# Attention in fp32 halves: the products with v cut at query 288 instead of 256

## The chip, the core and the metric

The program runs on one core of one Trainium2 chip. A core has five engines that run side by side and tell each other by semaphores when something is ready: PE (TensorE, matrix products), DVE (VectorE), ACT (ScalarE), POOL (GpSimd), and SP (SyncE), which here only starts transfers. The metric is the device time of one execution in microseconds (us), lower is better.

## The reference, cut to what matters

```python
def _attn_ref(q, k, v, f):                # 4 x 8 heads, 576 queries and keys, 64 values each
    scores = scale * np.matmul(q, k.transpose(0, 1, 3, 2))
    cum = np.cumsum(np.log(np.clip(f, 0.0001, 1.0)), axis=-1)
    decay = cum[:, :, :, None] - cum[:, :, None, :]
    scores = np.where(causal, -1000000000.0, scores + decay)
    attn = np.exp(scores - np.max(scores, axis=-1, keepdims=True))
    attn = attn / (np.sum(attn, axis=-1, keepdims=True) + 1e-09)
    return np.matmul(attn, v)

x = attn_out.transpose(0, 2, 1, 3).reshape(2304, 512)
h = x @ w_in;   x = np.maximum(0.01 * h, h) @ w_out          # 512 -> 2048 -> 512
h = x @ w2_in;  ...softmax, layer norm...;  out = ln @ w2_out  # 512 -> 1024 -> 512
```

The mask is causal: query t needs keys 0 to t only. The change is in the last line of the attention, `attn @ v`.

## The kernel before

Everything runs in fp32 accuracy out of pairs of rounded halves: a number is kept as a high part and a low part (fp32r), and a product is taken as two or three products of parts. The 32 heads are worked off in 16 pairs (`hp`), the first and the last written out and the 14 between in a loop whose body is the same for every pair; each head is cut into QB = 5 query blocks of 128 (the last has 64), so a pair has ten steps, k = 0 to 9. A step handles one query block i = k % 5, and its work is spread over the engines as follows.

- PE, `scores(k + 4)`: queries times keys for the block four steps ahead, i.e. 128, 256, 384, 512 or 576 keys wide (the 576 as two products of 288 in two banks), in two passes (`k_hh`, `k_ll`, lines 1087 and 1091) with the mask added in bf16 between them (line 1090).
- DVE, `decay(k + 4)` (line 876): adds the decay and takes the row's minimum of the negated scores (`negmax`), written to `sc`.
- ACT, `exp(k + 4)` (line 673): the exponential with its row sum, followed by a short read of the sum.
- PE, `turn(k)` (line 1104): transposes the block's exponentials, i + 1 squares, into bank 4 or 5. It waits until `lower(k - 2)` has freed that bank (`pt_lo`).
- ACT, `upper(k)` (line 682): the high half of the turned block into `pth`. DVE, `lower(k)` (line 882): the low half into `ptl`.
- PE, `weigh(hp, hh, half, j)` (line 1128): the products with v for key block j, one with `pth` and one with `ptl`, summed in bank 6 (first part of the queries) or 7 (second part). The queries are cut in two parts by `PV_COLS`. A key block j only meets queries from 128 j on, so the products narrow as j grows.
- ACT, `copy_low` (line 691): copies the lower 64 partitions of the sum to `o_low`. DVE, `combine` (line 894): adds the upper 64 to it and stores the head's output in `xT`, and frees the bank (`o_done`).
- POOL, `split_v` and `split_qk` (lines 536 to 555): cuts q, k and v of coming heads into halves. `split_v` waits until the head that used the same buffer has finished its products with v (`pv_done`). Over the last eight pairs POOL also has pieces of the normalisation and splitting of the first chunk of x (lines 564 to 579), one piece a pair.

The order on each engine is written out by hand, and every engine works strictly in that order. On PE, a step is `scores`, then the products with v due in it, then `turn`. The first part of a head's products is done in the step i = 1 of the next head (`EARLY_STEP`), called the early block here; the second part is done in the steps i = 3 (key blocks 0, 1, 2: the late block) and i = 4 (key blocks 3, 4). On DVE, `combine` of the second part stands in the step i = 1 of the head after, between `decay` and `lower`, and `combine` of the first part in the step i = 2. The late block writes bank 7, so its first product waits for the `combine` of the second part of the head before. On ACT, `copy_low` of the first part stands in step i = 1, of the second part in step i = 4.

After attention come the two dense layers of the first block in chunks of 384 tokens (lines 1146 to 1215) and those of the second in 18 tiles; the last pair's steps already hold the first two products of them (`hidden`), which need weights that POOL splits after its attention work.

Of the kernel before, what the change touches and what calls it, by code (L numbers as in the profile page):

```python
# [23 lines left out]
P = 128  # L24
# [12 lines left out]
def mlp_attention_kernel(nc, qkT, v, f, w_in, w_out, w2_in, w2_out, g_ln, ident_in, out):  # L37
    HEADS, S, D = v.shape
# [3 lines left out]
    QB = -(-S // P)  # L42
    LAST = S - (QB - 1) * P
    SP_ = QB * P
    HALF = S // 2
# [22 lines left out]
    with ctx:  # L68
# [106 lines left out]
        def sem(name):  # L175
            return ctx.enter_context(nc.semaphore(name))
# [28 lines left out]
        pt_lo = sem("pt_lo")  # L205
# [96 lines left out]
        SPLIT_PAIR = NORM_PAIR + KD  # L302
        assert SPLIT_PAIR + KD <= PAIRS

        PV_COLS = ((0, 2 * P), (2 * P, S))

        def turned_view(k, i):

# [341 lines left out]
        def _(act):  # L650
# [33 lines left out]
            def copy_low(hp, hh, half):  # L684
# [3 lines left out]
                if not (isinstance(g, int) and g == 0):  # L688
                    act.wait_ge(o_done, 2 * g + half - 1)
                q0, q1 = PV_COLS[half]  # L690
                nc.scalar.activation(o_low[:, q0:q1], bank[D:P, 6 + half, 0:q1 - q0], ACT.Copy).then_inc(o_low_done, 1)
# [135 lines left out]
        def _(dve):  # L827
# [57 lines left out]
            def offset(hp):  # L885

                return (hp % PPB) * TOK + (hp // PPB) * S

            def combine(hp, hh, half):

                g = 2 * hp + hh
                dve.wait_ge(o_low_done, 2 * g + half + 1)
                q0, q1 = PV_COLS[half]
                nc.vector.tensor_tensor(xflat[D * hh:D * hh + D, bass.ds(offset(hp) + q0, q1 - q0)],
# [170 lines left out]
        def _(pe):  # L1065
# [41 lines left out]

            EARLY_KEYS = -(-PV_COLS[0][1] // P)
            EARLY_STEP = 1
# [3 lines left out]
            def weigh(hp, hh, half, j):  # L1113

                g = 2 * hp + hh
                q0, q1 = PV_COLS[half]
                if j == 0:
                    pe.wait_ge(pt_lo, QB * g + (2 if half == 0 else QB))
                    if half == 0:
                        pe.wait_ge(v_lo, g + 1)  # L1120
                    if isinstance(g, int) and g == 0:
                        pe.wait_ge(first_dec, 2)
                    if not (isinstance(g, int) and g == 0):
                        pe.wait_ge(o_done, 2 * g + half - 1)
                last_key = (q1 - 1) // P
                a0 = max(q0, P * j)
                for t in (pth, ptl):
                    last = mm(bank[:, 6 + half, a0 - q0:q1 - q0], v_hl[hh][:, j, :], t[hh][:, j, a0:q1],  # L1128
                              start=(j == 0 and t is pth), stop=(j == last_key and t is ptl))
                if j == last_key:  # L1130
                    last.then_inc(pv_done, 1)
# [17 lines left out]
            def late_half(hp, k, first):  # L1149

                for j in LATE_HALF[k % QB]:
                    if k >= QB:
                        weigh(hp, 0, 1, j)
                    elif not first:
                        weigh(hp - 1, 1, 1, j)

            def early_half(hp, k, first):

                if k % QB == EARLY_STEP:
                    for j in range(EARLY_KEYS):  # L1160
                        if k >= QB:
                            weigh(hp, 0, 0, j)
                        elif not first:
                            weigh(hp - 1, 1, 0, j)
# [158 lines left out]
```

## Time and profile before

| | us |
|---|---|
| median of 3 runs | 829.66 (828.95 to 830.02) |
| the profiled execution, its own time | 829.14 |
| its span, first to last instruction | 827.3 |
| attention, about | 0 to 229 |
| granted TensorE clock, mean | 0.996 |

The profile is of one execution. A product is given by its moving operand: `128x320` is 128 partitions by 320 columns, here 320 queries. Products overlap in the pipeline, so the time that one takes from the next is read from start to start, not from its duration. `x6` in a row of the timeline is six like instructions in a row, merged. ACT and DVE instructions overlap by some hundredths of a microsecond too.

### The profile page before, as it was taken

The page shows a single profiled execution, that of the slowest core. Times are in us where ns is not written, and L with a number is a line of the kernel's source. Part 1 is how long each engine was busy: PE and PEld are TensorE (multiplying, and loading weights), DVE is VectorE, ACT ScalarE, POOL GpSimd, SP SyncE. Part 2 cuts the span into 40 slices and gives each one's busy share as a digit, 9 for nine tenths or more (in the row PEclk, how much of TensorE's full clock was granted, in tenths as well). Part 3 has the DMA queues.
Part 4 walks back from the last instruction along what each step waited for, and adds up shares of the span by engine and source line. Part 5 has one row for each costly group of instructions (what it writes and reads, how often), then busy time and mean ns, then how long its engine had stood idle before and what let it go on. Part 6 is the DMA issues. An engine that isn't in the chain of part 4 may idle for free.

```text
span 827.3 us, 14809 instructions
## 1 busy us (share of the span) xinstructions
PE 804.9 (97%) x4652; PEld 738.6 (89%) x4652; DVE 541.0 (65%) x1224; ACT 374.9 (45%) x853; POOL 288.1 (35%) x304
## 2 busy tenths in 40 slices
PE   5999999999999999999999999999999999999998
PEld 4888888888899999999999999999998888888886
DVE  6699899998779943443443444344446888888872
ACT  6799999999711211111111111111115566666643
POOL 5778888999755310010010002000445211111100
PEclk9899999999999999999999999999999999999999
DMA  7656667665354300010010020000131334333341
GB/s 174 149 145 167 169 172 180 156 155 151 99 150 145 99 16 1 1 39 1 1 39 1 1 48 17 0 1 1 44 135 39 115 122 135 134 128 131 128 140 51
DMA packets 63852, 74.06 MB, mean 90 GB/s; under 512 B 25856, under 2 KB 46976, under 8 KB 63808
## 3 DMA queue, kind: packets, MB, share of 16 engines
q1 hardware_dynamic: 63808, 73.48, 32.2%
q8 instruction: 27, 0.44, 0.2%
q14 instruction: 17, 0.14, 0.1%
HBM read 59.61 MB, written 13.84 MB: 89 GB/s over the span
## 4 chain that ended last, share of the span: by engine, by line
PE 86%; POOL 4%; issue 4%; DVE 3%; ACT 2%; DMA 1%; DVEq 0%; SPq 0%; ACTq 0%; POOLq 0%
PE bank L1146 23%; PE bank L1211 15%; PE bank L1252 11%; PE bank L1274 8%; PE bank L1215 8%; PE bank L1128 6%; PE bank L1104 5%; PE bank L1277 4%; PE bank L1091 3%; PE bank L1087 3%; DMA wout_raw<-in_w_out 1%; PE bank L1090 1%; DVE ptl L882 1%; POOL k_ll L540 1%; POOL q_hl L543 1%
## 5 line engine op out<-in xcount | busy, mean ns | idle before, releaser
L731 ACT ACTIVATE slope_h<-bank 128x384 f32<-128x384 f32 x96 | 47.2, 492 | 318.2 <-PE bank L1146 277.0
L967 DVE TENSOR_TENSOR g<-bank,slope_h 128x384 f32<-128x384 f32 x96 | 53.4, 556 | 187.7 <-ACT slope_h L731 187.7
L1211 PE MATMUL bank<-gh,wouth 128*128 128x384 f32 x384 | 128.6, 335 | 1.2 <-DVE gh L971 0.8
L1146 PE MATMUL bank<-xh,winh 128*128 128x384 f32 x384 | 128.5, 335 | 0.2 <-POOL winl L608 0.2
L1211 PE MATMUL bank<-gh,woutl 128*128 128x384 f32 x384 | 128.3, 334 | 0.0
L1146 PE MATMUL bank<-xl,winh 128*128 128x384 f32 x384 | 128.3, 334 | 0.0
L1146 PE MATMUL bank<-xh,winl 128*128 128x384 f32 x384 | 128.3, 334 | 0.0
L673 ACT ACTIVATE sc<-sc,negmax 128x128 f32<-128x128 f32 (+4 forms) x160 | 95.7, 598 | 7.8 <-DVE negmax L876 7.4
L564 POOL TENSOR_TENSOR xT<-xT,xl 128x384 f32<-128x384 f32 x20 | 21.5, 1107 | 207.1 <-DMA xl<-rinv_scratch 207.1
L876 DVE CUSTOM_DVE_ANT_0 sc<-bank,dec 128x128 f32<-128x128 f32 (+4 forms) x160 | 86.1, 538 | 10.2 <-PE bank L1091 5.9
L882 DVE TENSOR_TENSOR ptl<-bank,pth 128x128 fp32r<-128x128 f32 (+4 forms) x160 | 77.8, 486 | 13.8 <-ACT pth L682 8.3
L1215 PE MATMUL bank<-gl,wouth 128*128 128x384 f32 x384 | 82.1, 334 | 0.0
L1104 PE MATMUL bank<-ident,sc 128*128 128x128 f32 (+1 forms) x480 | 75.2, 265 | 6.1 <-DVE ptl L882 4.1
L682 ACT ACTIVATE pth<-bank 128x128 fp32r<-128x128 f32 (+4 forms) x160 | 69.4, 434 | 16.6 <-PE bank L1104 12.3
L1087 PE MATMUL bank<-k_hh,q_hl 128*128 128x128 f32 (+2 forms) x192 | 72.9, 385 | 2.3 <-POOL q_hl L543 2.3
L1211 PEld LDWEIGHTS bank<-gh,wouth 128*128 128x128 f32 x384 | 72.0, 188 | 2.2 <-DVE gh L971 1.5
L1091 PE MATMUL bank<-k_ll,q_hl 128*128 128x128 f32 (+2 forms) x192 | 73.4, 382 | 0.0
L1146 PEld LDWEIGHTS bank<-xh,winh 128*128 128x128 f32 x384 | 72.1, 188 | 0.5 <-POOL winl L608 0.5
L1211 PEld LDWEIGHTS bank<-gh,woutl 128*128 128x128 f32 x384 | 72.1, 188 | 0.0
L1146 PEld LDWEIGHTS bank<-xh,winl 128*128 128x128 f32 x384 | 72.1, 188 | 0.0
L1146 PEld LDWEIGHTS bank<-xl,winh 128*128 128x128 f32 x384 | 72.1, 188 | 0.0
L973 DVE TENSOR_TENSOR gl<-g,gh 128x384 fp32r<-128x384 f32 x96 | 67.6, 704 | 3.3
(111 smaller groups left out, 1704.0 us busy)
## 6 DMA issues: line engine op xcount, KB each, us to landing
qk_raw<-in_qkT SPq DMA_DIRECT2D x64, 288.0 KB, 4.2
dec<-cum_scratch SPq DMA_DIRECT2D x31, 288.0 KB, 3.6
y_scratch<-yq SPq DMA_DIRECT2D x17, 512.0 KB, 2.6
yT<-y_scratch SPq DMA_DIRECT2D x68, 128.0 KB, 2.6
win_raw<-in_w_in SPq DMA_DIRECT2D x24, 256.0 KB, 3.0
wout_raw<-in_w_out SPq DMA_DIRECT2D x18, 256.0 KB, 2.7
out_x<-o_t SPq DMA_DIRECT2D x18, 256.0 KB, 2.9
v_raw<-in_v SPq DMA_DIRECT2D x32, 128.0 KB, 2.9
```

Of the source, the lines that this page charges most:

```text
L673: nc.scalar.activation(sc[i][:, 0:w], sc[i][:, 0:w], ACT.Exp, bias=negmax[:, k:k + 1], scale=-1.0, accum_out=sums[hh][:, i, 0:1]).then_inc ...
L682: nc.scalar.activation(pt_view(pth[hh], i), turned_view(k, i), ACT.Copy).then_inc(pt_hi, 1)
L876: nc.vector.tensor_tensor_reduce(by_part(sc[i], i), src, by_part(dec[hh], i), -(D ** -0.5), 3e38, ALU.add, ALU.min, negmax[:, k:k + 1]).th ...
L882: nc.vector.tensor_tensor(pt_view(ptl[hh], i), turned_view(k, i), f32(pt_view(pth[hh], i)), ALU.subtract).then_inc(pt_lo, 1)
L973: nc.vector.tensor_tensor(gl[n % 2][:], g32[:], f32(gh[n % 2][:]), ALU.subtract).then_inc(g_lo, 1)
L1087: mm(o, lhs, k_hh[hh][:, c0:c1], start=True, stop=False)
L1091: last = mm(o, lhs, k_ll[hh][:, c0:c1], start=False, stop=True)
L1104: last = nc.tensor.transpose(bank[:, 4 + k % 2, rows * j:rows * j + rows], sc[i][0:rows, P * j:P * j + P], ident[0:rows, 0:rows])
L1146: last = mm(o, w[:, n, k, :], x[:, k, :], start=(m == 0), stop=(m == len(passes) - 1))
L1211: mm(bank[:, 4 + k, 0:CH], w[:, n, P * k:P * k + P], gh[n % 2][:], start=(n == 0 and w is wouth), stop=False)
L1215: last = mm(bank[:, 4 + k, 0:CH], wouth[:, n, P * k:P * k + P], gl[n % 2][:], start=False, stop=(n == NF - 1))
L1252: last = mm(bank[:, tile_banks(t)[half], :], x[:, k, :], w[:, k, cols], start=(k == 0 and w is w2inh and x is x2h[p]), stop=(k == KD - 1 a ...
```

## The change

The cut between the two parts of a head's queries moves from 256 to 288. The first part now touches three key blocks instead of two, since queries 256 to 287 also meet the key block that begins at 256; its wait asks for three turned blocks of the head instead of two. The steps in which the parts are done stay where they are.

```diff
@@ -302,7 +302,7 @@
-        PV_COLS = ((0, 2 * P), (2 * P, S))
+        PV_COLS = ((0, HALF), (HALF, S))
@@ -1115,7 +1115,7 @@
                 g = 2 * hp + hh
                 q0, q1 = PV_COLS[half]
                 if j == 0:
-                    pe.wait_ge(pt_lo, QB * g + (2 if half == 0 else QB))
+                    pe.wait_ge(pt_lo, QB * g + (EARLY_KEYS if half == 0 else QB))
```

`HALF` is 288 and `P` is 128. `EARLY_KEYS = -(-PV_COLS[0][1] // P)` (line 1109) goes from 2 to 3 with the cut.

On PE, in the loop over pairs, the early block of a head stands before the two transposes of step i = 1 (`pth`/`ptl` are the turned exponentials, `v_hl` the value halves, the number behind a name its buffer):

```order
-L1128 MATMUL bank<-pth_92,v_hl_83 128x256
-L1128 MATMUL bank<-ptl_94,v_hl_83 128x256
-L1128 MATMUL bank<-pth_92,v_hl_83 128x128
-L1128 MATMUL bank<-ptl_94,v_hl_83 128x128
+L1128 MATMUL bank<-pth_92,v_hl_83 128x288
+L1128 MATMUL bank<-ptl_94,v_hl_83 128x288
+L1128 MATMUL bank<-pth_92,v_hl_83 128x160
+L1128 MATMUL bank<-ptl_94,v_hl_83 128x160
+L1128 MATMUL bank<-pth_92,v_hl_83 128x32
+L1128 MATMUL bank<-ptl_94,v_hl_83 128x32
 L1104 MATMUL bank<-ident,sc_88 128x128 x2
```

The block gets 32 more columns in each of its four products and a third pair of 32 columns.

Two steps later, also on PE, the late block stands before the four transposes of step i = 3:

```order
-L1128 MATMUL bank<-pth_92,v_hl_83 128x320
-L1128 MATMUL bank<-ptl_94,v_hl_83 128x320
-L1128 MATMUL bank<-pth_92,v_hl_83 128x320
-L1128 MATMUL bank<-ptl_94,v_hl_83 128x320
-L1128 MATMUL bank<-pth_92,v_hl_83 128x320
-L1128 MATMUL bank<-ptl_94,v_hl_83 128x320
+L1128 MATMUL bank<-pth_92,v_hl_83 128x288
+L1128 MATMUL bank<-ptl_94,v_hl_83 128x288
+L1128 MATMUL bank<-pth_92,v_hl_83 128x288
+L1128 MATMUL bank<-ptl_94,v_hl_83 128x288
+L1128 MATMUL bank<-pth_92,v_hl_83 128x288
+L1128 MATMUL bank<-ptl_94,v_hl_83 128x288
```

Its six products lose 32 columns each; the four products of step i = 4 (192 and 64 columns) stay as they are.

On DVE, in the same loop, `combine` of the second part stands where it stood (`ISA` and `REGISTER_ALU` are waits and address arithmetic):

```order
 L892 ISA
 L894 ISA x2
-L894 TENSOR_TENSOR xT<-bank,o_low 64x320
+L894 TENSOR_TENSOR xT<-bank,o_low 64x288
 L881 REGISTER_ALU
 L882 TENSOR_TENSOR ptl_94<-bank,pth_92 128x2x128
```

Only its width changes, and that of the first part's `combine` from 256 to 288; `copy_low` on ACT changes by the same widths. POOL and SP have the same instructions in the same order as before.

## Rows read from the trace of the kernel before

**Rows 1.** The page, part 1: busy time, share of the span, instructions.

```profile
PE 804.9 (97%) x4652; PEld 738.6 (89%) x4652; DVE 541.0 (65%) x1224; ACT 374.9 (45%) x853; POOL 288.1 (35%) x304
```

**Rows 2.** Chain of waits, 100 to 114 us: start, us, what.

```profile
102.69 0.29 ACT pth L682
...
103.00 0.30 DVE ptl L882
...
103.44 0.52 PE bank L1104 x3
```

**Rows 3.** PE in order of time, 100 to 114 us: start, us, line, operation, operands.

```profile
100.24 0.22 PE L1128 MATMUL bank<-pth,v_hl 128*128 128x64 f32 x1
100.30 0.28 PE L1128 MATMUL bank<-ptl,v_hl 128*128 128x64 f32 x1
100.50 0.52 PE L1104 MATMUL bank<-ident,sc 64*128 64x64 f32 x5
...
102.94 0.36 PE L1091 MATMUL bank<-k_ll,q_hl 128*128 128x256 f32 x1
...
104.02 0.42 PE L1091 MATMUL bank<-k_ll,q_hl 128*128 128x384 f32 x1
104.39 0.39 PE L1128 MATMUL bank<-pth,v_hl 128*128 128x320 f32 x1
...
105.34 0.60 PE L1104 MATMUL bank<-ident,sc 128*128 128x128 f32 x4
...
107.52 0.29 PE L1091 MATMUL bank<-k_ll,q_hl 128*128 128x288 f32 x1
107.65 0.29 PE L1087 MATMUL bank<-k_hh,q_hl 128*128 128x288 f32 x1
...
113.37 0.52 PE L1104 MATMUL bank<-ident,sc 64*128 64x64 f32 x5
```

**Rows 4.** PE in order of time, last pair, POOL-bound until 212 us.

```profile
213.45 0.37 PE L1091 MATMUL bank<-k_ll,q_hl 128*128 128x256 f32 x1
213.66 0.49 PE L1104 MATMUL bank<-ident,sc 128*128 128x128 f32 x3
```

**Rows 5.** Groups by form, 40 to 213 us: busy us, mean ns, idle before.

```profile
L894 DVE TENSOR_TENSOR xT<-bank,o_low 64x320 f32 x26 | 12.6, 483 | 4.2 <-issue 3.8
...
L691 ACT ACTIVATE o_low<-bank 64x320 f32<-64x320 f32 x27 | 11.7, 434 | 0.7
...
L894 DVE TENSOR_TENSOR xT<-bank,o_low 64x256 f32 x27 | 11.2, 416 | 0.4
...
L691 ACT ACTIVATE o_low<-bank 64x256 f32<-64x256 f32 x26 | 9.9, 382 | 0.6
```

**Rows 6.** DVE in order of time, 100 to 114 us.

```profile
103.76 0.48 DVE L894 TENSOR_TENSOR xT<-bank,o_low 64x320 f32 x1
...
106.32 0.16 DVE L907 TENSOR_REDUCE sums_e<-sums 128x5 f32<-128x10 f32 x1
106.61 0.69 DVE L882 TENSOR_TENSOR ptl<-bank,pth 128x512 fp32r<-128x512 f32 x1
```

**Rows 7.** ACT in order of time, 100 to 114 us.

```profile
113.65 0.19 ACT L673 ACTIVATION_READ_ACCUMULATOR sc<-sc,negmax 128x1 f32 x1
113.93 0.44 ACT L682 ACTIVATE pth<-bank 128x320 fp32r<-128x320 f32 x1
```

**Rows 8.** POOL in order of time, 120 to 218 us: idle and its releaser in brackets.

```profile
126.59 0.46 POOL L553 TENSOR_SCALAR v_hl<-v_raw 128x320 fp32r<-128x320 f32 x1 [0.93 <-PE bank L1128]
...
165.22 0.46 POOL L553 TENSOR_SCALAR v_hl<-v_raw 128x320 fp32r<-128x320 f32 x1 [0.30 <-PE bank L1128]
...
212.40 0.46 POOL L553 TENSOR_SCALAR v_hl<-v_raw 128x320 fp32r<-128x320 f32 x1 [0.22 <-POOL q_hl L543]
```

**Rows 9.** Chain of waits, 48 to 54 us.

```profile
50.59 0.48 PE bank L1128 x4
51.06 0.27 ACT pth L682
```

## The prediction

> **What bounds the kernel now.** I read the page first: PE is busy 97% of the span, but its ends are modelled, so this says only where to look [rows 1]. The chain of waits comes next. In the attention it is not PE alone: once per head it leaves PE and runs ACT `upper` at 102.69, DVE `lower` at 103.00, then the three transposes of step i = 2 at 103.44 [rows 2]. Then I read PE from start to start [rows 3]: the five transposes that close a head start at 100.50, and two heads later at 113.37, so a pair takes 12.87 us. Last comes POOL [rows 8]. At 126.59 it still sat idle for PE, 0.93 us. From there it has one more piece per pair, and up to 212.40 its gaps are 0.22 us, its own turn-round, but for four of 0.28 to 0.30 between 139 and 178 us, of which 165.22 is shown. So the attention has two paces: the loop over PE, ACT and DVE until about 126 us, and POOL from there to 212.
>
> **The early block grows.** A 288-column product starts 0.13 us before the next (107.52 to 107.65), 0.45 ns a column, so 32 columns are 14 ns [rows 3]. Four products gain them: 0.06 us. The pair of 32 columns has no row. The nearest is the pair of 64: 0.06 from the first product to the second, 0.20 from the second to the transposes [rows 3]. Below, two at 0.06 make 0.12; above, 0.26. I take 0.15, nearer the low end, since the way from the last product to the transposes is paid today as well. Growth 0.21, between 0.18 and 0.32.
>
> The Trainium skill (TensorE: Matmul & The Clock Gate, section "LDWEIGHTS (loading the stationary operand)") says that a weight load costs its 128 columns at 1.2 GHz, about 107 ns, however narrow the product. As an estimate from that, the pair costs 0.21, growth is 0.27, and the sum below ends 0.2 us higher. The row speaks against it as a floor for each product: a 64-column one is followed after 0.06 us [rows 3].
>
> What hides the growth: behind the block stand two transposes, a score product of 256 columns (102.94), and then PE waits for `lower`, until 103.44, 0.50 us later [rows 3, 2]. Where nothing is waited for, the same step takes 0.21 [rows 4]. So 0.29 us of cover, enough for 0.21. If it is gone, every us of growth above it goes on the loop. The wait for three blocks instead of two costs nothing: the transposes of step i = 0, ahead of it in PE's queue, already waited for the fourth block of that head.
>
> **The late block shrinks.** Six products lose 14 ns each: 0.08 us of the 0.95 between 104.39 and 105.34 [rows 3].
>
> **combine and copy_low.** DVE `combine` takes 483 ns at 320 columns and 416 at 256, so 32 columns are 33 ns; ACT `copy_low` 434 and 382, so 26 ns [rows 5]. The second part loses them, the first gains them. The late block's first product waits for `combine` of the second part: that ends at 104.24 [rows 6], the product starts at 104.39, while PE, behind the 384-column product at 104.02, would be free at about 104.29 (0.21 for 256 columns and 0.06 for 128 more) [rows 3, 4]. So these 0.03 us are on the path.
>
> **What a pair gains.** In the second head of a pair, late block and `combine` give 0.11. What is late next is DVE's own queue: its reduction ends at 106.48 and `lower` starts at 106.61, 0.13 of room [rows 6]. All 0.11 are kept. In the other head ACT runs without a break; its last read ends at 113.84 and `upper` starts at 113.93, behind transposes that began at 113.37 [rows 7, 3]. The earlier PE frees only about 0.07; the longer and the shorter `copy_low` cancel. Sum 0.18 per pair. The bounds are 0, should ACT and DVE set the pace, and 0.25 with every term counted.
>
> **The sum.** The even pace begins at about 28 us. Up to 126.59 that is 98.6 / 12.87 = 7.7 pairs: -1.38 us (0 to -1.9). From there POOL's work is fixed. It gains only its four waits for PE of about 0.07: -0.27 [rows 8]. At three places PE stands on the chain with no cover, and the growth shows: the first heads before 28 us (0.21 - 0.08 = +0.13), the stretch from 212 to 217 us (+0.13), and the last head's products before 229 us, where `combine` and `copy_low` of the second part also end the chain (0.21 - 0.08 - 0.06 = +0.07). Together +0.33, between 0.24 and 0.66. Everything later starts from the end of the attention and moves along with it. Total -1.32 us: the profiled execution's 829.14 us becomes 827.8. It stands 0.5 below the median of 829.66; from the median, the forecast is 828.3. Its own range is 827.6 to 829.3.
>
> **Rivals.**
> - *The gain runs through the whole attention.* POOL would have to have room after 126 us: 189 / 12.87 = 14.7 pairs at 0.18 are 2.6, less 0.33: 827.4; at 0.25 each, 826.3. For it: POOL still waited a little for PE at 165.22. Against: at 212.40 it waits for itself alone [rows 8].
> - *ACT and DVE set the pace and the pairs gain nothing.* For it: ACT has 0.09 us left before `upper` in one head and DVE 0.13 in the other [rows 6, 7]. Against: both are waits for PE, and waits can shrink. Only the +0.33 is left: 830.0.
> - *Slower: the early block outgrows its cover.* Place: PE before the three transposes. If each 32-column product costs what the last 64-column one took to hand over, 0.20, growth is 0.46, 0.17 over the cover. Less the 0.08 of the late block that is 0.09 per head, 15 heads up to 126 us: +1.4; the three open places at 0.46 - 0.08, less 0.06, give +1.1: 832.1. It decides from a growth of 0.29 on, and outweighs the late block from 0.37. For it: one chain puts the early block, at 50.59, right before ACT's `upper` at 51.06, as though ACT waited for it [rows 9]. Against: that `upper` waits for a transpose that stands ahead of the block in PE's queue and for a head two back, so I read the succession as chance.
> - That the change does not do what it says is excluded: the order of PE's instructions shows the new widths.
>
> **How the numbers follow.** This kernel's measurement can tell about 0.2%, 1.66 us, from no change, so faster is below 828.0 and slower above 831.3. The forecast has 0.50: of it 0.16 falls below 828.0, 0.33 within, 0.01 above. The gain through the whole attention has 0.20, all faster. No gain has 0.18, all within. The outgrown cover has 0.12, of it 0.10 slower and 0.02 within. Faster 0.36, same 0.53, slower 0.11. The range of 826.9 to 830.3 leaves out the lower part of the first rival (0.07) and the last one (0.11).
>
> **What the profile after would show.** Late block to its transposes 0.87 instead of 0.95 us. Early block longer by 0.18 to 0.32, the transposes of step i = 2 still released by DVE. Pair period about 12.69 before 126 us, and POOL's first wait-free head some 1.4 us earlier. From there POOL without waits for PE, 12.8 us a pair. The forecast is wrong if the period does not fall, if PE is found waiting for nothing before the three transposes, or if POOL goes on waiting for PE after 130 us.

## The result, and the profile after

| | before | after |
|---|---|---|
| median, 6 runs each | 828.47 us | 824.41 us (824.02 to 825.36) |
| ratio of the runs | | 0.995 (95% interval 0.9937 to 0.9963) |
| two later comparisons, 12 runs of after each | | 0.9962 (0.9948 to 0.9976), 0.9968 (0.9954 to 0.9981) |
| profiled span | 827.3 us | 822.6 us |

The changed kernel is faster by 4.1 us here, by 3.2 and 3.1 us in the later comparisons. The intervals of the three ratios overlap, so they do not tell these gains apart. The forecast was 1.3 us less than the 829.66 us of before, and the time lies below its range. Before itself measured 828.47 us in this comparison, 1.2 us less than the forecast started from.

A pair of heads answers to [rows 3]. PE in order of time, after; columns start, duration, instruction:

```profile
97.42 0.53 PE L1104 MATMUL bank<-ident,sc 64*128 64x64 f32 x5
...
98.99 0.35 PE L1128 MATMUL bank<-pth,v_hl 128*128 128x288 f32 x1
...
99.50 0.22 PE L1128 MATMUL bank<-pth,v_hl 128*128 128x32 f32 x1
99.56 0.26 PE L1128 MATMUL bank<-ptl,v_hl 128*128 128x32 f32 x1
99.67 0.44 PE L1104 MATMUL bank<-ident,sc 128*128 128x128 f32 x2
...
100.11 0.36 PE L1091 MATMUL bank<-k_ll,q_hl 128*128 128x256 f32 x1
100.34 0.52 PE L1104 MATMUL bank<-ident,sc 128*128 128x128 f32 x3
...
101.25 0.37 PE L1128 MATMUL bank<-pth,v_hl 128*128 128x288 f32 x1
...
102.13 0.60 PE L1104 MATMUL bank<-ident,sc 128*128 128x128 f32 x4
...
110.02 0.52 PE L1104 MATMUL bank<-ident,sc 64*128 64x64 f32 x5
```

The late block takes 101.25 to 102.13, 0.88 instead of 0.95. The pair of 32 columns hands over after 0.06 and then 0.11 us. From the score product of 256 columns to the three transposes it is 0.23, where before it was 0.50 and where nothing is waited for 0.21 [rows 3, 4]: the cover is used up in this head almost to the last, and held. The three transposes still start 0.15 us after DVE's `lower` ends (100.19 us), as before (103.29 and 103.44). Two heads on, the five transposes start at 110.02: the pair takes 12.60 us, 0.27 less than before.

POOL answers to [rows 8]. In order of time, after; the idle time and what ended it stand in brackets:

```profile
122.97 0.46 POOL L553 TENSOR_SCALAR v_hl<-v_raw 128x320 fp32r<-128x320 f32 x1 [0.81 <-PE bank L1128]
...
161.44 0.46 POOL L553 TENSOR_SCALAR v_hl<-v_raw 128x320 fp32r<-128x320 f32 x1 [0.22 <-POOL q_hl L543]
...
208.61 0.46 POOL L553 TENSOR_SCALAR v_hl<-v_raw 128x320 fp32r<-128x320 f32 x1 [0.22 <-POOL q_hl L543]
```

POOL's last long wait for PE ends 3.62 us earlier than before (122.97 against 126.59). From there to the last but one `split_v` it takes 85.64 us instead of 85.81: PE is no longer waited for at all, and hardly anything is won.

The loop itself does not slow down there. Its pair period stays 12.87 us in before and 12.60 to 12.74 us after until PE has to wait for POOL's `q_hl`, which is much later than POOL's last long wait for PE. PE in order of time, before:

```profile
198.89 0.32 PE L1087 MATMUL bank<-k_hh,q_hl 128*128 128x128 f32 x1 [0.48 <-POOL q_hl L543]
```

and after:

```profile
181.66 0.32 PE L1087 MATMUL bank<-k_hh,q_hl 128*128 128x128 f32 x1 [0.74 <-POOL q_hl L543]
```

In after, POOL takes 12.8 us a pair while it has a piece of the normalisation and 13.4 us from 174 us on, where it has a piece of the splitting. PE runs ahead of it until the halves that POOL has ready are used up, and what it had gained since that wait is lost again in the last pairs.

Where the time went, from eleven profiles. The marks are `decay` of the 576-wide block, one per head, heads counted from 0; "dense" is from the first product of the dense layer to the span's end. All in us. "Pair" is the period between 40 and 130 us in heads that nothing holds up; in before, before_again, last_head_288, copy288 and combine288 single heads there take 0.1 to 0.6 us longer than their like, for a reason that stays open. Labels are those of the experiments below.

| kernel | pair | heads 1 to 4 | 4 to 18 | 18 to 31 | dense |
|---|---|---|---|---|---|
| before | 12.87 | 24.93 | 90.20 | 83.90 | 605.23 |
| before_again | 12.87 | 24.10 | 90.86 | 84.08 | 605.48 |
| copy288 | 12.82 | 22.05 | 90.29 | 84.16 | 605.39 |
| combine288 | 12.80 | 24.04 | 90.75 | 84.70 | 605.37 |
| evict288 | 12.74 | 25.74 | 89.53 | 83.65 | 605.57 |
| last_head_288 | 12.87 | 23.70 | 90.50 | 83.95 | 604.14 |
| after | 12.60 | 23.21 | 88.15 | 84.04 | 604.16 |
| after_again | 12.59 | 23.16 | 88.09 | 84.05 | 604.14 |
| after_third | 12.59 | 24.41 | 88.07 | 83.85 | 603.80 |
| last_head_256 | 12.59 | 24.70 | 88.11 | 83.93 | 604.15 |
| no_pair32 | 12.59 | 23.71 | 88.37 | 83.76 | 604.95 |

The first column is the change's own work. The second differs between like kernels by more than between the cuts, so the 1.7 us that the first two profiles lie apart there cannot be put down to the change. The third carries the gain: 2.1 us between before and after, of which the seven pairs make 1.9 and one longer head of before 0.2; it is more against before_again, in which single heads lost up to 0.4 us. In the fourth there is none, as the loop's gain of its first pairs is lost in its last ones. The fifth adds 1.1 to 1.7 us.

### The profile page after: what moved, and what is told of

Read it like the earlier page. It is cut to its first block, busy times and chain, and to the rows that moved or that the text cites. A ratio compares the mean times of both kernels' runs of the same rounds, so it can differ in the third digit from the quotient of the medians.

```text
span 822.6 us, 14937 instructions
## 1 busy us (share of the span) xinstructions
PE 805.1 (98%) x4716; PEld 743.2 (90%) x4716; DVE 539.8 (66%) x1224; ACT 374.5 (46%) x853; POOL 289.1 (35%) x304
## 4 chain that ended last, share of the span: by engine, by line
PE 86%; POOL 9%; issue 1%; DMA 1%; DVE 1%; ACT 1%; SPq 0%; POOLq 0%; DVEq 0%
PE bank L1146 24%; PE bank L1211 16%; PE bank L1252 11%; PE bank L1274 8%; PE bank L1215 8%; PE bank L1128 5%; PE bank L1104 4%; PE bank L1277 4%; PE bank L1091 3%; PE bank L1087 3%; POOL k_ll L540 2%; POOL q_hl L543 2%; POOL v_hl L555 1%; PE bank L1090 1%; POOL k_hh L538 1%
```

## The experiments

**before_again** and **after_again**: both kernels once more, unchanged.

> The kernel before, once more, for a second profile. What is asked is how much of the 4.7 us between the two profiled spans is not the change. Three places are in doubt. Between 19 and 28 us the first trace of before shows the half clock until 27 us, the changed kernel's until 24.7, and POOL's first wait for PE ends 1.19 us apart (28.47 and 27.28). After the attention the first trace of before waits 7.25 us for wout_raw. If the clock stretch is chance, this profile shows it of another length and its first POOL wait ends anywhere from 27.3 to 28.5. If it belongs to the kernel, 28.5 again. The pair period in the even part should be 12.87 us again under every theory.

> The changed kernel, once more, for a second profile and a narrower interval. Ratio 0.995 (about 824.4 against 828.5 us). Pair period 12.60 again. If the early clock stretch is chance, its first POOL wait for PE may end up to a microsecond later than 27.28; if it is the change's doing, at 27.3 again.

Measured: 829.6 us (one run) and 825.45 us (ratio above). The periods repeat to 0.01 us. POOL's first wait for PE ends at 27.71 us in before_again (28.47 in before) and at 27.53 in after_again (27.28 in after), so its place differs between executions of one kernel. The stretch at half clock differs too: by windows of 2 us (after the window its length, then busy time and instructions of PE, weight loads, DVE, ACT, POOL, then the granted clock, DMA share, GB/s), before:

```profile
24.00:26.00 2.00, 2.00 (x9) 1.91 (x9) 1.77 (x7) 1.06 (x3) 1.92 (x2) 0.50 1.13 216
26.00:28.00 2.00, 2.00 (x13) 1.76 (x12) 0.03 (x1) 0.66 (x2) 0.38 (x1) 0.71 0.28 48
```

and copy288, which has the cut at 256 too:

```profile
24.00:26.00 2.00, 2.00 (x18) 1.70 (x17) 1.75 (x6) 1.50 (x6) 1.92 (x2) 1.00 1.08 198
26.00:28.00 2.00, 1.99 (x14) 1.63 (x15) 1.97 (x8) 1.85 (x6) 1.46 (x3) 1.00 0.17 60
```

PE is idle before it in both, 1.49 us in before and 1.05 in copy288, and then has a granted clock of 0.50 (1.2 GHz) for about 7 us in before and never in copy288. The length of the idle time does not decide it: combine288 has more of it than before, and no half clock from there to 28 us. PE in order of time, before and then combine288, with the window of combine288:

```profile
20.54 0.47 PE L1087 MATMUL bank<-k_hh,q_hl 128*128 128x128 f32 x1 [1.49 <-POOL q_hl L543]
...
21.02 0.33 PE L1091 MATMUL bank<-k_hh,q_hl 128*128 128x128 f32 x1 [1.69 <-POOL q_hl L546]
...
24.00:26.00 2.00, 2.00 (x18) 1.75 (x17) 1.72 (x6) 1.65 (x5) 1.92 (x2) 1.00 1.11 214
```

no_pair32 had none there either, but lost the time again at a transfer of `dec`: PE was idle for 2.44 us and then had a granted clock of 0.50 from 38 to beyond 41 us. Its chain of waits:

```profile
32.62 4.37 DMA dec<-cum_scratch
37.68 0.43 DVE xT L894
38.25 1.78 PE bank L1128 x6
```

Both belong to the first heads of any version. My +0.13 there cannot be seen under them.

**no_pair32**

```diff
-            EARLY_KEYS = -(-PV_COLS[0][1] // P)
+            EARLY_KEYS = PV_COLS[0][1] // P
-                last_key = (q1 - 1) // P
+                last_key = EARLY_KEYS - 1 if half == 0 else (q1 - 1) // P
```

> The changed kernel without the third pair of products (32 columns) of the early block: queries 256 to 287 lack the keys from 256 on. My theory, that the growth of the early block lies under PE's wait for lower: pair period still 12.60 us (at most 0.03 less), time within 0.7 us of the changed kernel, the rest being the three places with no cover. Rival, that PE is now the bound of one head in two, since its gap before the three transposes there is 0.22 us as where nothing is waited for: the period falls by 0.10 or more, and the time by up to 1 us before POOL takes over, 1.5 us in all.

Measured: period 12.59 us, 826.69 us, ratio to before 0.9976 (0.9963 to 0.999), 1.2 us above after_again, beside which it ran and whose interval (0.9948 to 0.9976) touches its own. The period says that the pair of 32 columns is hidden in the loop, to 0.01 us. The rival, which wanted 0.10, falls. The time is worse than I expected, where I had allowed at most 0.7 us; its profile shows +0.55 in heads 1 to 4 and +0.81 in the dense stretch against after_again, places that also differ between profiles of like kernels.

**evict288**, **copy288**, **combine288**: the kernel before with only the evictions cut at 288 (both, `copy_low` alone, `combine` alone). The edit of evict288; `combine` gets the like:

```diff
+        OUT_COLS = ((0, 0, HALF), (2 * P, HALF, S))
...
-                q0, q1 = PV_COLS[half]
-                nc.scalar.activation(o_low[:, q0:q1], bank[D:P, 6 + half, 0:q1 - q0], ACT.Copy).then_inc(o_low_done, 1)
+                b0, q0, q1 = OUT_COLS[half]
+                nc.scalar.activation(o_low[:, q0:q1], bank[D:P, 6 + half, q0 - b0:q1 - b0], ACT.Copy).then_inc(o_low_done, 1)
```

In copy288 and combine288 the widths of the two are set apart, (288, 288) for the one and (256, 320) for the other, and `o_low` has 32 spare columns.

> The kernel before with its products as they were (256 and 320 queries), but copy_low and combine cut at 288 and 288; queries 256 to 287 are then read from bank 6 where nothing of this head stands. It takes the second part's combine and copy_low alone. By my prediction's terms combine alone gives 0.03 per head: period 12.80 us (12.87 less 0.07), time 0.5 us below before. Rival, that the shorter products do it all: period 12.87 and the time of before. Other rival, that the shorter combine and copy_low carry most of the 0.27: period 12.70 or less, time 2 us below before.

> The kernel before with copy_low on ACT cut at 288 and 288 columns, while products and combine stay at 256 and 320; o_low gets a spare stretch, and 32 columns of the second part are summed with zeros. Together the two evictions gave 0.13 us a pair (12.87 to 12.74). By my prediction the copies cancel within the loop: 12.87. My theory now, that each term counts in both heads: two times 0.026 less, 12.82. Third theory, that combine does it all: 12.87.

> The kernel before with combine on DVE cut at 288 and 288 columns, while products and copy_low stay at 256 and 320; queries 256 to 287 are then sums of other columns. By my prediction combine of the second part stands on the path in both heads, but ACT keeps part of it: 12.83. My theory now, that it counts in full in both heads: 12.80. If combine carries all of the 0.13: 12.74.

Measured, the 576-wide `decay` of the same head two pairs running. evict288:

```profile
115.57 0.76 DVE L877 CUSTOM_DVE_ANT_0 sc<-bank,dec 128x576 f32<-128x576 f32 x1
...
128.30 0.76 DVE L877 CUSTOM_DVE_ANT_0 sc<-bank,dec 128x576 f32<-128x576 f32 x1
```

12.73 here, 12.74 as the median of eight. copy288:

```profile
113.00 0.76 DVE L880 CUSTOM_DVE_ANT_0 sc<-bank,dec 128x576 f32<-128x576 f32 x1
...
125.80 0.76 DVE L880 CUSTOM_DVE_ANT_0 sc<-bank,dec 128x576 f32<-128x576 f32 x1
```

12.80 here, median 12.82. combine288:

```profile
114.98 0.76 DVE L880 CUSTOM_DVE_ANT_0 sc<-bank,dec 128x576 f32<-128x576 f32 x1
...
127.78 0.76 DVE L880 CUSTOM_DVE_ANT_0 sc<-bank,dec 128x576 f32<-128x576 f32 x1
```

12.80. So the shorter second-part copy gives 0.05 a pair, twice 0.026; the shorter `combine` 0.07, twice 0.033; both together 0.13. The products give the rest, 12.74 to 12.60, 0.14, about twice the 0.07 that the late block lost. The terms add, each in both heads, as the distances of one head's 576-wide `decay` to the next show (in us, in turn the shorter and the longer one):

| kernel | | |
|---|---|---|
| before | 6.18 | 6.69 |
| copy288 | 6.16 | 6.66 |
| combine288 | 6.15 | 6.65 |
| evict288 | 6.12 | 6.62 |
| after | 6.04 | 6.56 |

 In evict288 the total time (828.38 us, ratio 0.9992, 0.9978 to 1.0006) does not show its 0.9 us; in its profile heads 1 to 4 were the slowest of the eleven. copy288 and combine288 have one run each, 827.17 and 829.63 us, too few for a comparison of times.

**pieces_last_before** and **pieces_last_after**: POOL's eight pieces for the first chunk of x behind its attention work, in either kernel.

```diff
-                    if known and hh == 1 and NORM_PAIR <= hp < NORM_PAIR + KD:
-                        normalise_first(hp - NORM_PAIR)
-                    if known and hh == 1 and SPLIT_PAIR <= hp < SPLIT_PAIR + KD:
-                        split_first(hp - SPLIT_PAIR)
+                    if known and hh == 1 and hp == PAIRS - 1:
+                        for k in range(KD):
+                            normalise_first(k)
+                        for k in range(KD):
+                            split_first(k)
```

> The kernel before with POOL's eight pieces for the first chunk of x moved behind its attention work, after the last split_v, so that POOL has no extra work in pairs 8 to 15. The total is longer (PE then waits for these pieces, some 8 to 9 us), and is not what is asked. Asked is when the last head's three transposes (at 219.76 us in before) start. If POOL sets the pace after about 130 us: the period stays 12.87 to the end, no stall of PE for q_hl, and that point comes 2 to 3 us earlier. If not: at the same time.

> The same move in the changed kernel. If POOL caps the gain, the period stays 12.60 to the end, and the distance of the attention's end to that of the same move in before is 15 pairs at 0.27, about 4.0 us (plus or minus the clock stretch at 20 to 28 us), against 2.4 to 3.6 with the pieces in place. If POOL does not cap it, the distance is the same as with the pieces in place.

Measured, `decay` of head 18 and of head 31 in order of time, pieces_last_before:

```profile
135.78 0.76 DVE L877 CUSTOM_DVE_ANT_0 sc<-bank,dec 128x576 f32<-128x576 f32 x1
...
218.79 0.76 DVE L877 CUSTOM_DVE_ANT_0 sc<-bank,dec 128x576 f32<-128x576 f32 x1
```

and pieces_last_after:

```profile
133.79 0.76 DVE L877 CUSTOM_DVE_ANT_0 sc<-bank,dec 128x576 f32<-128x576 f32 x1
...
215.18 0.74 DVE L877 CUSTOM_DVE_ANT_0 sc<-bank,dec 128x576 f32<-128x576 f32 x1
```

The totals are 838.78 and 834.64 us (one run each), longer as expected, as PE waits 8.7 us for POOL ahead of the dense layer. The two stretches here are 83.01 and 81.39 us: without the pieces the gain runs on, 1.62 us in these 13 heads. With them it is nothing (83.90 to 84.04). The period stayed 12.59 in pieces_last_after to the end. From head 4 to the last, 13.5 pairs, the two are 3.8 us apart; I had expected 4.0 over 15 pairs. That POOL caps the gain, by its work after its last wait for PE at 123 to 127 us, is shown. The part of my expectation that before itself would reach its last transposes 2 to 3 us earlier was too large: 0.9 us from head 18 on.

**pieces_early1** and **pieces_early2**: the pieces one and two pairs earlier.

```diff
-        NORM_PAIR = ROWS_PAIR + 2
+        NORM_PAIR = ROWS_PAIR + 1
-        ROWS_PAIR = PPB + 2
+        ROWS_PAIR = PPB + 1
```

The first line pair is in both, the second in pieces_early2 alone; each piece's rows get a semaphore of their own.

> The changed kernel with POOL's eight pieces one pair earlier (pairs 7 to 14 instead of 8 to 15), each with its own semaphore for its rows. POOL runs without a wait one pair longer, but the last piece (1.5 us) leaves the stretch between the last split_v and the first weight split. If POOL's fixed work sets the end of the attention: 0.5 us faster than the changed kernel. If it does not, no change.

> The same two pairs earlier (pairs 6 to 13), the rows loaded one pair earlier too. POOL's spare time of two more pairs (about 0.25 us a head beyond what the pieces need) takes up part of the pieces. If POOL's fixed work sets the end: about 1.2 us faster than the changed kernel. If PE, DVE and ACT set it: no change. Slower if the row transfers meet the loads of q, k and v.

Measured: 826.76 us, ratio 0.9963 (0.9949 to 0.9977), and 827.32 us, 0.997 (0.9951 to 0.9989). The ratios, each to runs of before beside it (829.85 us here), are no lower than those of the changed kernel. The expectation of 0.5 and 1.2 us failed. In pieces_early2 heads 18 to 31 take 85.29 us instead of 84.04, and the stretch from there to the dense layer 3.08 instead of 3.65. PE begins to wait for POOL's `q_hl` at 173.01 us in pieces_early1 and at 158.38 in pieces_early2, where in after it is 181.66. My reading is that POOL cannot save up its spare time: its `split_v` waits for PE in every head (0.5 to 0.8 us), so work moved earlier makes it the bound earlier.

**after_third** and **split_act_dve**: the changed kernel, and one in which ACT takes the high halves of the first chunk and DVE the low ones.

```diff
+                    if k == 0 and isinstance(hp, int) and SPLIT_PAIR <= hp < SPLIT_PAIR + KD:
+                        first_hi(hp - SPLIT_PAIR)
+                    if k == 7 and isinstance(hp, int) and SPLIT_PAIR <= hp < SPLIT_PAIR + KD:
+                        chunk_lo(0, 0, hp - SPLIT_PAIR)
```

The first two lines are ACT's, the last two DVE's; `split_first` is gone from POOL, and the loops of ACT and DVE are written out for pairs 12 to 14.

> The changed kernel, for a comparison on the same chip with the next one. Ratio to before 0.995 to 0.996; pair period 12.60 again; the stretches before 45 us as long as chance has them (23.2 to 25.7 us from the second to the fifth head).

> The changed kernel with the four pieces that split the first chunk of x taken from POOL: the high halves on ACT (step 0 of pairs 12 to 15, where ACT waits 0.3 us), the low halves on DVE (step 7). POOL's work per pair falls from 13.4 to 11.9 us there. If POOL caps the gain: period in pairs 12 to 15 falls from about 13.4 to 12.7 to 13.1 (12.60 and at most 0.5 for the added ACT and DVE work), the weight split after the last split_v starts 1.5 us earlier, in all 2 to 4 us faster than the changed kernel. If ACT and DVE have no room: no change or up to 1 us slower.

Measured: 825.27 us (ratio 0.9968) and 824.78 us (0.9963, 0.9947 to 0.9979). The 0.5 us between them is inside either interval. Heads 18 to 31 take 83.42 instead of 83.85, the stretch behind them 4.31 instead of 3.65. POOL is relieved: it waits for PE again, 1.46 us up to 201.27. PE no longer waits for its `q_hl`, but 0.3 to 0.7 us at a time for DVE and ACT, and 0.98 us for POOL's first weights ahead of the dense layer (0.38 in after_third). No version here is shown to beat the changed kernel.

**last_head_288** and **last_head_256**: the cut of the last head alone, at 288 in the kernel before and at 256 in the changed one, to find the shorter dense stretch.

```diff
+        def part_cols(hp, hh):
+            return LAST_COLS if isinstance(hp, int) and hp == PAIRS - 1 and hh == 1 else PV_COLS
```

> The kernel before with the cut at 288 in the last head alone (its copy of the first part waits for one more combine). Asked is the stretch from the first product of the dense layer to the end of the span: 605.2 to 605.6 us in five kernels with the cut at 256, 603.8 to 604.2 in three profiles of the changed kernel. If the 1.3 us come from where the last head's products put DVE's and POOL's splits of the weights against each other: about 604.1 here. If they come from something else in the changed kernel: 605.4.

> The changed kernel with the cut back at 256 in the last head alone. The same question from the other side: about 605.4 us from the dense layer's first product to the end if the last head's products decide it, 604.1 if not. The pair period stays 12.60 us.

Measured: 604.14 and 604.15 us (total 827.02 and 825.90 us, one run each). The first agrees with the last head's products deciding it, the second contradicts. What the traces do show is two courses of the weight transfers behind the attention. POOL in order of time, before:

```profile
231.73 0.62 POOL L606 TENSOR_SCALAR winh<-win_raw 128x512 fp32r<-128x512 f32 x1 [0.19 <-DMA win_raw<-in_w_in]
...
240.91 0.92 POOL L606 TENSOR_SCALAR winh<-win_raw 128x512 fp32r<-128x512 f32 x1 [6.88 <-DMA win_raw<-in_w_in]
```

and last_head_288:

```profile
238.98 0.82 POOL L612 TENSOR_SCALAR winh<-win_raw 128x512 fp32r<-128x512 f32 x1 [4.12 <-DMA win_raw<-in_w_in]
```

A longest wait of 6.6 to 6.9 us goes with 605.2 to 605.6 us (five profiles, all with the cut at 256), one of 4.0 to 4.2 with 603.8 to 604.2 (five, last_head_256 and last_head_288 among them); no_pair32 lies between, with 6.4 and 604.95. In the first five and in no_pair32 PE waits for DVE's `gh` in the first products of the second layer, 0.5 to 0.8 us in all, in the other five not at all. The wait alone does not fix the stretch: pieces_early1 has 5.8 and 603.7 us, pieces_early2 6.7 and 604.5. What tips the transfers into the one course or the other stays open. All three profiles of the changed kernel had the short stretch, both of before the long one. If their other runs went the same way, which no profile shows, 1.1 to 1.7 us of the measured gain come from here and not from the loop.

## Why the prediction was right or wrong, point by point

- **The early block grows.** Right: the two transposes behind it start 2.25 us after the five instead of 2.04, growth 0.21. The pair of 32 columns took 0.17 of it where I took 0.15 (99.50 to 99.67), the four longer products the rest. The cover held, in line with no_pair32. The load time worked out from the Trainium skill (TensorE: Matmul & The Clock Gate, "LDWEIGHTS (loading the stationary operand)") would have made 0.27, as an estimate; the trace stays below it, with 0.06 and 0.11 from the 32-column products to what follows.
- **The late block shrinks.** Right: 0.07 measured, 0.08 said.
- **combine and copy_low.** The prices per 32 columns were right (33 and 26 ns, doubled 0.07 and 0.05 a pair measured).
- **What a pair gains.** This is the step that failed: 0.18 said, 0.27 measured. I held the other head to 0.07 because ACT had only 0.09 of room, and let the copies cancel. I had counted ACT's room from the end of its sum read (113.65 + 0.19) to `upper` at 113.93 [rows 7]. ACT in order of time, before and then after:

```profile
110.27 0.19 ACT L673 ACTIVATION_READ_ACCUMULATOR sc<-sc,negmax 128x1 f32 x1
110.36 0.36 ACT L682 ACTIVATE pth<-bank 128x256 fp32r<-128x256 f32 x1
...
97.87 0.19 ACT L673 ACTIVATION_READ_ACCUMULATOR sc<-sc,negmax 128x1 f32 x1
97.99 0.44 ACT L682 ACTIVATE pth<-bank 128x320 fp32r<-128x320 f32 x1
```

  An `upper` can start 0.09 us after the read starts, well before its 0.19 are over; the trace of before already showed it. From start to start I had 0.28 us, so the room was 0.19 and not 0.09. It took the full 0.14 of product, `combine` and copy: after, the same distance is 0.12. In the second head I had counted 0.11, without the shorter copy. My upper bound of 0.25 a pair was too low as well: it counted product and `combine` in both heads, but the copy in one alone.
- **The sum.** 7.7 pairs at 0.27 would have been 2.1 instead of 1.38, and heads 4 to 18 did gain 2.1 us. POOL's -0.27 came out as -0.17: its run lost its waits for PE (85.81 to 85.64). Of the three places without cover the last but one can be read. POOL waits there for PE, before:

```profile
217.08 0.46 POOL L553 TENSOR_SCALAR v_hl<-v_raw 128x320 fp32r<-128x320 f32 x1 [3.26 <-issue]
```

  and after:

```profile
213.46 0.46 POOL L553 TENSOR_SCALAR v_hl<-v_raw 128x320 fp32r<-128x320 f32 x1 [3.44 <-issue]
```

  From 212.40 and 208.61 that is 4.68 and 4.85 us, +0.17 where I said +0.13. So between head 18 and the dense layer the two kernels are equal to 0.1 us (87.56 and 87.68). That nothing moves behind the attention was the second step that failed, a term put at nothing: 1.1 us in the first pair of profiles, its cause open. It weighs more than the pairs, which with 0.27 would have brought the forecast to 827.6 us, still inside the range.
- **Two paces.** POOL's last wait for PE was the right place to count the gain up to. But the loop did not change its pace at 126 us, as I wrote: it kept 12.87 us until PE waited for POOL at 198.89 us.
- **The rival of the gain through the whole attention** lay nearer to the time, with 827.4 us, but by luck: its cause is not the one at work, as pieces_last shows that POOL does cap the gain. The rival of no gain falls with the period. The outgrown cover falls with no_pair32, and its reading of [rows 9] with it: `upper` did not wait for the early block. It starts 0.21 us after ACT's sum read starts in both traces (102.48 and 102.69 before, 99.38 and 99.59 after), though the block has grown.
- **The range** was too narrow. Its inner part, 827.6 to 829.3 us, is not what its terms give: their bounds add up to 827.7 to 830.1 from the median. Heads 4 to 18, the stretch to the dense layer and the dense stretch make -2.1 + 0.1 - 1.1 = -3.1 us in the first pair of profiles, which is what the two later comparisons measured (-3.2 and -3.1). The first, -4.1, has about 1 us more, which lies inside its interval (-5.2 to -3.1). Of the 3.9 us between the forecast and 824.41 us, 1.2 are the lower time of before itself.

## What to carry to other kernels

Before calling an engine the next bound, measure from start to start how close two of its instructions can stand, in a place where nothing is waited for; a row's duration overstates what it keeps the engine. Work can be made longer at no price where an engine already waits, if the cover is measured against the same step without a wait: here 0.21 us more of products cost nothing and 0.07 us less elsewhere paid in full. A gain in a loop ends where another engine takes over; find that engine's last wait for the loop, and count pairs up to there, even if the loop keeps its pace for longer.

## What the runs showed of the hardware that I had not expected

- A granted clock of 0.50 behind one idle spell of PE (1.05 to 1.96 us, ending at 20.5 to 21.3 us) lasted from nothing to about 7 us in the eleven profiles. combine288 had 1.69 us idle and none of it, before 1.49 idle and 7 us. Together with the arrival of `dec` (4.37 us in one case) it goes with heads 1 to 4 taking from 22.1 to 25.7 us.
- ACT started an `upper` 0.09 us after the start of a sum read whose own row lasts 0.19 us (110.27 and 110.36 in before).
- The same queue of weight transfers behind the attention took one of two courses in ten of the eleven profiles, with 6.6 to 6.9 or 4.0 to 4.2 us of longest wait, and with some 1.2 us more or less up to the end. The cut of the last head does not decide between them.
